# Attention pairs one and two steps further apart, routing on fp32r and VectorE, weights in quarters, four output buffers

**Profiler page.** The page is one execution under the profiler, slowest core; times in us unless marked ns, Lnnn a source line. Parts: engine busy times, 40 slices in busy tenths (PEclk is TensorE's granted clock), DMA queues, the critical chain, the costliest instruction groups (busy, mean ns, idle before and its releaser), DMA issues.

```text
span 684.8 us, 11443 instructions
## 1 busy us (share of the span) xinstructions
PE 645.7 (94%) x3430; PEld 520.8 (76%) x3431; DVE 272.8 (40%) x603; ACT 261.8 (38%) x505; POOL 112.9 (16%) x253
## 2 busy tenths in 40 slices
PE   8799997977899999999999999999999999999994
PEld 7566665666688888888788888888888888888883
DVE  5567774754444645545642631113111112211110
ACT  2567664722446656465743621113211113211112
POOL 3025552562000000000220400001300001000002
PEclk9989998987899999999999999999999999999997
DMA  8954564216647466675692310000300000000001
GB/s 260 349 179 140 149 212 156 85 59 217 216 162 275 165 225 233 186 247 180 214 357 88 109 32 0 1 0 16 107 0 0 0 0 34 27 0 0 0 0 61
DMA packets 36023, 81.17 MB, mean 119 GB/s; under 512 B 2656, under 2 KB 14048, under 8 KB 35616
## 3 DMA queue, kind: packets, MB, share of 16 engines
q0 software_dynamic: 13296, 55.35, 23.2%
q1 hardware_dynamic: 22128, 24.49, 11.8%
q10 hardware_dynamic: 576, 1.05, 0.4%
HBM read 65.37 MB, written 15.51 MB: 118 GB/s over the span
## 4 chain that ended last, share of the span: by engine, by line
PE 82%; DMA 5%; DVE 4%; issue 4%; ACT 2%; POOL 2%; POOLq 0%; ACTq 0%; DVEq 0%; SPq 0%
PE wide L642 14%; PE wide L643 14%; PE wide L644 14%; PE bank L642 8%; PE bank L644 8%; PE bank L643 8%; PE bank L565 4%; PE bank L579 3%; PE wide L591 2%; DMA v_own<-v_in 2%; PE wide L548 2%; PE wide L670 1%; DMA raw<-wab_in 1%; DVE score L1010 1%; PE wide L615 1%
## 5 line engine op out<-in xcount | busy, mean ns | idle before, releaser
L642 PE MATMUL wide<-ffn_xT,wbuf 128*128 128x512 f32 x288 | 112.0, 389 | 0.0
L643 PE MATMUL wide<-ffn_xT,wbuf 128*128 128x512 f32 x288 | 112.0, 389 | 0.0
L644 PE MATMUL wide<-ffn_xT,wbuf 128*128 128x512 f32 x288 | 112.0, 389 | 0.0
L1155 DVE TENSOR_TENSOR prod<-wide,a_sb 128x512 f32<-128x512 f32 x36 | 24.9, 691 | 194.2 <-ACT a_sb L864 194.2
L1110 DVE TENSOR_TENSOR wbuf<-raw,wbuf 128x2048 f32 (+1 forms) x36 | 80.9, 2288 | 34.1 <-ACT wbuf L793 34.1
L864 ACT ACTIVATE a_sb<-wide 128x512 f32<-128x512 f32 x36 | 21.5, 597 | 188.3 <-PE wide L644 188.3
L793 ACT ACTIVATE wbuf<-raw 128x2048 f32 (+1 forms) x36 | 66.8, 1906 | 15.1 <-issue 7.4
L753 ACT ACTIVATE prob<-score,negmax 128x256 f32<-128x256 f32 x96 | 48.2, 503 | 57.7 <-DVE negmax L1010 56.5
L643 PEld LDWEIGHTS wide<-ffn_xT,wbuf 128*128 128x128 f32 x288 | 54.1, 188 | 11.3
L642 PEld LDWEIGHTS wide<-ffn_xT,wbuf 128*128 128x128 f32 x288 | 54.1, 188 | 11.2
L644 PEld LDWEIGHTS wide<-ffn_xT,wbuf 128*128 128x128 f32 x288 | 54.1, 188 | 11.2
(11 more groups left out here) (165 smaller groups left out, 1072.5 us busy)
## 6 DMA issues: line engine op xcount, KB each, us to landing
raw<-w_in POOLq DMA_DIRECT2D x16, 2048.0 KB, 9.8
raw<-wab_in POOLq DMA_DIRECT2D x3, 2048.0 KB, 9.3
k_sb<-k_in SPq DMA_DIRECT2D x12, 448.0 KB, 4.1
slot_x<-x_sorted SPq DMA_DIRECT2D x17, 257.0 KB, 2.7
y_sorted<-slot_y SPq DMA_DIRECT2D x16, 257.0 KB, 6.4
q_sb<-q_in SPq DMA_DIRECT2D x12, 256.0 KB, 3.0
v_own<-v_in SPq DMA_DIRECT2D x12, 256.0 KB, 3.0
v_win<-v_in SPq DMA_DIRECT2D x12, 192.0 KB, 2.6
```

The source lines that it names most:

```text
L642: nc.tensor.matmul(out, left[0], right[0], start=first, stop=False)
L643: nc.tensor.matmul(out, left[0], right[1], start=False, stop=False)
L644: return nc.tensor.matmul(out, left[1], right[0], start=False, stop=last)
L1155: V.tensor_tensor(prod[:, f % 2, :], ab_ps[f % 2][1], a_sb[:], ALU.mult).then_inc(s_g, 1)
```

**Old kernel.**

- time, median of 3: 681.59 us (681.23 to 687.24)
- the profiled execution: 686.94 us, its span 684.8 us
- busy in the span: TensorE 645.7 (94%), VectorE 272.8 (40%), ScalarE 261.8 (38%), GpSimd 112.9 (16%)
- TensorE busy, 0 to 150 us / 150 to 180 us: 130.5 us / 22.6 us
- granted clock, 30 to 60 / 60 to 90 / 90 to 120 / 150 to 180 us: 0.89 / 1.00 / 0.89 / 0.78
- low half of a weight piece, VectorE, 128x2048 (L1110): 2288 ns
- rank products L602 / L603 of the 11th tile, TensorE: 0.39 / 0.37 us
- third output copy after the second, last chunk: 2.71 us in the chain, on a store

**Computes.**

```python
# inputs float32: q, k, v (2, 8, 768, 64); n_global 8, n_local 96
scores = q @ k.T / sqrt(64)                      # per batch and head
bias = -slope[h] * where(is_global & ~is_local, n_local, abs(rel))
scores = where(is_global | is_local, scores + bias, -1e9)   # is_local: 0 <= rel < n_local
a = exp(scores - scores.max(-1)); a /= a.sum(-1) + 1e-9
x = (a @ v), heads joined                        # (1536, 512)

logits = x @ w_gate                              # 8 experts, one is chosen (first maximum)
e = argmax(logits, 1)
p = exp(logits - max); p /= p.sum(-1) + 1e-9
g = sigmoid(x @ w_output_gate)
y = p[e] * g[e] * (relu(x @ w1[e]) @ w2[e])      # w1 (8, 512, 1024), w2 (8, 1024, 512)

out = ((y @ w_a) * (y @ w_b)) @ w_out            # w_a, w_b (512, 1536), w_out (1536, 512)
```

**Modification.**

- The transposes of a pair are made two steps after its scores and the product with the values three steps after (one and two before); `score`, `prob` and `negmax` hold 8 heads, not 4. The other parts of a tile move by one or two steps.
- `lower`, `ones`, `chosen` and `chosen_sum` go into the rank products as fp32r. `chosen_sum` starts at the first row of each expert's region, so that a rank is already a position.
- The position and the weight of a row are picked by VectorE (one instruction each with a sum), which had been a longer chain on GpSimd; ScalarE's router exponential waits for the shifted logits, not for the choice.
- The low halves of the first expert's weights are made by VectorE, one part of 512 columns at a time, not by GpSimd in runs of eight parts of 256.
- Pieces 0, 1 and 2 of the weights are loaded in four quarters each, spread over the tiles. The zero fill of `y_sorted` is 256 KB a tile from the queue of the tile loads, not two large transfers at the start.
- The number of slots is read into registers before the first slot, and the step for slot 1 stands outside the loop.
- The output has four buffers, not two.

```diff
+                  at("out_sb2", [P, DM], F32, 128 * KB), at("out_sb3", [P, DM], F32, 130 * KB)]
 
         att = 64 * KB
         q_sb = at("q_sb", [P, 2, PAIRS, P], F32, att)
...
+        negmax = at("negmax", [P, 8], F32, att + 63 * KB)
         rowsum = at("rowsum", [P, 2, H], F32, att + 63 * KB + 64)
...
-        LAG_T, LAG_PV = 1, 2
-
-        LAG_DEN, LAG_COPY, LAG_LOGIT, LAG_CHOICE, LAG_X, LAG_RANK, LAG_REXP, LAG_FACTS, LAG_WEIGHT = 5, 5, 6, 7, 9, 9, 9, 10, 11
...
+
+        def turned(j):
+
+            return (j - 2,)
+
+        def valued(j):
+
+            return (j - 3,)
+
+        LAG_DEN, LAG_COPY, LAG_LOGIT, LAG_CHOICE, LAG_X, LAG_REXP, LAG_RANK = 6, 7, 7, 8, 10, 9, 11
...
+        HIGH_AT, LOW_AT = (1, 3, 5, 6), (2, 4, 6, 7)
+
+        def first_part(b, it, start, i):
+
+            if b == 0:
+                return (0, 3 * it - 3 + i) if not start and i < 3 else None
+            if start:
+                return (0, 6 + i) if i < 2 else None
+            return 1, 4 * (it - T // 4 - 1) + i
...
+            def fill_slot(s):
...
+                sp.dma_start(y_sorted[bass.ds(s * P, P), :], zeros[:]).then_inc(s_fill, 16)
...
+                    if b:
+                        fill_slot(E + QT - 2 + par)
...
+                        if b == 0 and par == 0:
+                            sp.wait_ge(s_const, 6)
+                        fill_slot(E + b * QT + 2 * it + par - 2)
+            for s in range(E + T - 2, MAX_SLOTS):
+                fill_slot(s)
+            sp.wait_ge(s_fill, 16 * (MAX_SLOTS - E))
...
+            G.tensor_copy(chosen_sum[:, 0, :], c_start[:]).then_inc(s_const, 1)
+            G.tensor_copy(ones_r[:], ones[:]).then_inc(s_const, 1)
+            pool.wait_ge(s_const, 8)
+            G.tensor_copy(lower_r[:], lower[:]).then_inc(s_const, 1)
...
+            def load_quarter(n, i):
+                src = piece_source(n)
+                k = src.shape[1] // 4
+                o = i * (HALF // 4)
+                pool.dma_start(raw[:, n % 2, o:o + HALF // 4].rearrange("p (k n) -> p k n", k=k),
+                               src[:, i * k:(i + 1) * k, :]).then_inc(s_raw[n % 2], 16)
...
-            load_piece(0)
-
-
-            pool.wait_ge(s_const, 7)
-            middle = (E + MAX_SLOTS) // 2
-            for par, (t0, t1) in enumerate(((E, middle), (middle, MAX_SLOTS))):
-                pool.dma_start(y_sorted[t0 * P:t1 * P, :].rearrange("(t p) n -> p t n", p=P),
-                               zeros[:].unsqueeze(1).broadcast_to([P, t1 - t0, ROW])).then_inc(s_scat[par], 16)
-            pool.wait_ge(s_pv, PAIRS + 1)
-            load_piece(1)
+            for i in range(4):
+                if i:
+                    pool.wait_ge(s_qkdone, 2 * i)
+                load_quarter(0, i)
...
-                pool.wait_ge(s_choice, tt + 1)
-                pool.wait_ge(s_rankc, tt + 1)
                 pool.wait_ge(s_rexp, tt + 1)
-                G.tensor_tensor(f[:, 1, :], f[:, 1, :], c_region[:], ALU.add).then_inc(s_place, 1)
-                pool.wait_ge(s_place, 6 * tt + 1)
-                G.tensor_tensor(f[:, 3:6, :], f[:, 0:3, :],
-                                chosen[:, par, :].unsqueeze(1).broadcast_to([P, 3, E]), ALU.mult).then_inc(s_place, 1)
-                pool.wait_ge(s_place, 6 * tt + 2)
-                G.tensor_tensor(sums[:, :, 0:4], f[:, 2:6, 0:4], f[:, 2:6, 4:8], ALU.add).then_inc(s_place, 1)
-                pool.wait_ge(s_place, 6 * tt + 3)
-                G.tensor_tensor(sums[:, :, 4:6], sums[:, :, 0:2], sums[:, :, 2:4], ALU.add).then_inc(s_place, 1)
-                pool.wait_ge(s_place, 6 * tt + 4)
-                G.tensor_tensor(sums[:, :, 6:7], sums[:, :, 4:5], sums[:, :, 5:6], ALU.add).then_inc(s_place, 1)
-                pool.wait_ge(s_place, 6 * tt + 5)
+                G.tensor_tensor(sums[:, 0, 0:4], f[:, 2, 0:4], f[:, 2, 4:8], ALU.add).then_inc(s_place, 1)
+                pool.wait_ge(s_place, 4 * tt + 1)
+                G.tensor_tensor(sums[:, 0, 4:6], sums[:, 0, 0:2], sums[:, 0, 2:4], ALU.add).then_inc(s_place, 1)
+                pool.wait_ge(s_place, 4 * tt + 2)
+                G.tensor_tensor(sums[:, 0, 6:7], sums[:, 0, 4:5], sums[:, 0, 5:6], ALU.add).then_inc(s_place, 1)
+                pool.wait_ge(s_place, 4 * tt + 3)
...
-                G.tensor_scalar(denom[:, par, 0:1], sums[:, 1, 6:7], 1.0, denom[:, par, 1:2], ALU.add,
+                G.tensor_scalar(denoms[:, par, :], f[:, 0, :], 1.0, denom[:, par, 1:2], ALU.add,
                                 ALU.mult).then_inc(s_rden, 1)
-                G.tensor_copy(posi[:, par:par + 1], sums[:, 2, 6:7])
...
+                pool.wait_ge(s_x, tt + 1)
...
                 pool.wait_ge(s_numbered, tt + 1)
-                pool.wait_ge(s_rinv, tt + 1)
-                G.tensor_tensor(x_cur[:, par, DM:DM + 1], sums[:, 3, 6:7], denom[:, par, 1:2],
-                                ALU.mult).then_inc(s_weight, 1)
                 pool.wait_ge(s_weight, tt + 1)
+                pool.wait_ge(s_pos, tt + 1)
...
-            def low_parts(b, it):
...
-                for i in range(PARTS):
-                    part = number_of_part(b, it, i)
-                    pool.wait_ge(s_first_hi[b], part + 1)
-                    o = bass.ds(part * FIRST_PART, FIRST_PART)
-                    G.tensor_tensor(wbuf[:, 0, b, 1, o], raw[:, b, o], wbuf[:, 0, b, 0, o].bitcast(F32),
-                                    ALU.subtract).then_inc(s_first_lo[b], 1)
...
+            for it in range(T // 2):
                 for par in range(2):
-                    if not first or par:
+                    if it or par:
                         send(2 * it + par - 1, 1 - par)
+                    if 1 <= it <= T // 4 - 1:
+                        load_quarter(1, 2 * (it - 1) + par)
+                    elif it > T // 4:
+                        if it == T // 4 + 1 and par == 0:
+                            pool.wait_ge(s_first_lo[0], FIRST_PARTS)
+                        load_quarter(2, 2 * (it - T // 4 - 1) + par)
                     place(2 * it + par, par)
-                    if b is not None and par == 0:
-                        low_parts(b, it)
...
+                    in_=out_sb[t % CT][:], in_offset=None).then_inc(s_out[t % CT], 16)
...
-                    if behind(j, LAG_T, first, tail):
-                        w, jw = u - LAG_T, j - LAG_T
...
-                        pe.wait_ge(s_exp, 2 * w + 2)
...
-                    if behind(j, LAG_PV, first, tail):
...
-                        pe.wait_ge(s_pc[jw % 2], PAIRS * it + jw // 2 + 1)
...
-                        nc.tensor.matmul(rank_ps, lower[:], chosen[:, par, :], start=True, stop=False)
-                        nc.tensor.matmul(rank_ps, ones[:], chosen_sum[:, par, :], start=False, stop=True).then_inc(s_rank, 1)
+                        nc.tensor.matmul(rank_ps, lower_r[:], chosen[:, par, :], start=True, stop=False)
+                        nc.tensor.matmul(rank_ps, ones_r[:], chosen_sum[:, par, :], start=False, stop=True).then_inc(s_rank, 1)
...
+                    for jw in turned(j):
+                        if there(jw, first, tail):
...
+                            pe.wait_ge(s_exp, 2 * (BODY * it + jw) + 2)
...
+                    for jw in valued(j):
...
+                            c, par = jw % PAIRS, (jw // PAIRS) % 2
+                            pe.wait_ge(s_pc[jw % 2], PAIRS * it + jw // 2 + 1)
...
             slot_up(0, 0)
             transpose_x(1)
             transpose_h(0)
-            n = pe.value_load(table[0:1, 2 * SLOTS:2 * SLOTS + 1], min_val=E, max_val=MAX_SLOTS)
-            with pe.Fori(1, MAX_SLOTS) as s:
+            slot_up(1, second)
+            transpose_x(2)
+            slot_down(0, 0)
+            transpose_h(1)
+            with pe.Fori(2, MAX_SLOTS) as s:
...
+                    t = tile_at(j, LAG_COPY, first, tail)
+                    if t is not None:
+                        tt = 2 * it + t
+                        act.wait_ge(s_pv, PAIRS * tt + PAIRS)
+                        if not first or t:
+                            act.wait_ge(s_lg, tt)
+                        nc.scalar.activation(oT[:].rearrange("p k n -> p (k n)"), o_ps[t % 2], ACT.Copy).then_inc(s_oc1, 1)
+                    for jw in turned(j):
+                        if jw % 2 == 0 and there(jw, first, tail):
+                            w = BODY * it + jw
+                            act.wait_ge(s_pT, w + 1)
+                            if not first or jw >= 2:
...
-                        act.wait_ge(s_choice, 2 * it + t + 1)
+                        act.wait_ge(s_pick, 5 * (2 * it + t) + 2)
...
+                    for i in range(4):
+                        part = None if tail or j != HIGH_AT[i] else first_part(b, it, start, i)
+                        if part is not None:
+                            m, index = part
+                            act.wait_ge(s_raw[m], 64)
+                            o = bass.ds(index * FIRST_PART, FIRST_PART)
```

(121 more changed lines are left out.)

110 lines of the change are left out of this document (51 added, 59 removed).

**Estimate beforehand.** TensorE was taken to set the first stage's pace, with waits for values costing more and a serial end. Gains of 11 + 4 + 3 + 2 + 1 = 21 us take 681.6 to about 661 us, between 650 and 673 us.

**Outcome.** Faster: a run takes 2.6% less time than it did.

The changed kernel takes 664.82 us (664.09 to 667.78, 4 runs), the kernel before 681.42 us (681.23 to 687.24, 4 runs): a ratio of 0.9744, with an interval of 0.9713 to 0.9776, which is 17.4 us (15.3 to 19.6) less. The two profiled executions are 22.1 us apart in span (684.8 and 662.7), because the one of before, at 686.94 us, lies 5.5 us above its kernel's median; of what the traces show as gained, some 5 us belong to that execution and not to the change.

The account below looks back on a forecast made before the run.

Parts of the forecast that it names:

- The waits: First stage: TensorE's two waits for a tile's values, 7.21 and 8.83 us; spreading the transfers takes 11 of 16 us.
- the clock: First stage: scores run at half speed behind the waits for values; 4 of some 6 us lost that way were expected back.
- The end of the stage: Serial path to the last scatter: about 5 us taken off, 2 given back by one more step of lag, 3 us gained.
- the extra step: End of the first stage: one more step of lag was expected to give back 2 us.
- Low halves off GpSimd: First stage: this leaves the path to the last scatter; VectorE takes over eight us and comes near 26 of 30 us.
- The steps: Within a first-stage step little is left to gain: cheaper rank products, but more VectorE work; nothing counted.
- Later values: First stage: later values load makes TensorE wait 1.5 us in each of ten tiles; with other losses 688 us; slower chance 0.06.
- The number of slots: After the first slot: the 2.03 us of reading this number leave the chain, 2 us gained.
- the output buffers: Last stores: four of them save about 1 us.

**Why the prediction was right, and where its terms were off.**

The prediction was 661 us, between 650 and 673, with 0.84 for faster; measured were 664.82 us, 17.4 us less by the ratio, where the sum had 21. That the sum came so near is in part luck: the forecast had 15 us for the spread transfers and 6 us for all the rest, and the timed runs give 6 to 7 us for the first and, by difference, about 11 us for the second.

**The main cause** is the part of the change that spreads the transfers: three weight pieces in quarters and the zero fill at 256 KB a tile. It is the largest part that was measured by itself, but not the larger half of the gain. Put into the old kernel alone it took 6.4 us off (ratio 0.9906, interval 0.9869 to 0.9944), and taken out of the new one alone it gave some 7 us back (0.9847 against 0.9744). In the traces it makes the whole gain of the first stage's steps: from the first scores to the last ones they took 127.7 us before, 116.5 us with the whole change and 116.5 us with the spread transfers alone; with all else changed and the transfers whole, 124.8 us. The rest of the change gains elsewhere. Against the kernel with the spread transfers alone, the change's end of the stage is 4.3 us shorter (30.4 to 26.1 us), its slots 3.1 us (199.7 to 196.6 us), its last stage 1.6 us (315.7 to 314.1 us). The Trainium skill, in "DMA: Bandwidth & Descriptors", section "Issuing engines are not separate DMA queues", says that transfers started by different engines run on the same 16 DMA engines and interleave; the trace agrees: the 256 KB of values, 3.0 us in the median, took 7.21 and 8.83 us in the chain where a 2 MB piece or the bulk fill from another engine's queue was under way. Other loads of the tiles, from the same queue, were under way then too.

**The waits (forecast 11 of 16 us) and the clock (4 us).** The mechanism was right, the first size wrong: it read two transfer times in the chain, 7.21 and 8.83 us, as idle time of TensorE. For the first part of each TensorE still had transposes and products to do; it stood idle 7.1 us before the change and 0.8 us after, so 6.3 us and not 11. The clock gave 5.2 us (granted 0.95 over the steps before, 0.99 after), one more than forecast. Together 11.5, not 15 us, in these two traces, and 6 to 7 us by the timed runs, as the profiled execution of before was 5.5 us above its median. This is the term that is most off. With the waits for the values and half of the slow time taken off, the steps had 113.8 us before, 115.2 us with the spread transfers alone and 114.0 us with the whole change, so nothing else is needed to account for this stage.

**The end of the stage (forecast 3 us).** From the last scores to the first slot's product it took 28.5 us and takes 26.1 us, 2.4 less, but the forecast got there by other terms. The last scatter starts 14.2 us after the last scores (126.0 to 140.2) and not 19.6 us (138.7 to 158.3): 5.4 us gained, where the forecast had 5 less 2 for the extra step. Then the transfers took 3.0 us longer, by something not forecast at all: the scatter now starts when the 2 MB of zeros that fill up the experts' regions are being written, and takes 5.49 us, not 3.99, with the slot load at 4.27 us, not 2.76. With those writes moved behind the slot load the two were 4.05 and 2.62 us again, so the collision is shown. What it cost is less than its 3.0 us: TensorE makes 80 products that nobody reads between the last rank and the first slot, some 11 us of them, and after the change it waited only 0.8 us for the slot behind them (3.2 us before). With the writes moved the load landed while these products still ran, and the end of the stage was no shorter: 28.3 us, as ScalarE also issued four of the moved writes ahead of its copy of the slot. That kernel was 1.6% slower than the change: the moved writes took 9.09 us beside a weight piece and held up the second slot, and its slots took 205.4 us against 196.6 us.

**Low halves off GpSimd.** Put back there alone, they lengthened the end of the stage by 4.1 us and shortened the steps by 3.6 us (3.4 us without the waits for values and the low clock), in one trace each, and the time could not be told from the change's (ratio 0.9813, interval 0.9736 to 0.9890). Moving them was a trade and no gain that the runs can show. The forecast had VectorE near 26 of 30 us with them; between 60 and 90 us it was busy for 23.75 us.

**The steps (forecast nothing).** This held as a sum, but as a cancellation. With the transposes and values one step earlier again the changed kernel was 1.5% slower (0.9890) and its steps took 124.7 us, 8.2 us more. With low halves on GpSimd the same edit cost 7.7 us (120.6 against 112.9), so the later steps do not merely pay for a busier VectorE. Without the waits for values and the low clock the two figures are 10.3 and 7.1 us, so a busier VectorE may make the lag worth more. With the old lag TensorE's products waited 11.1 us for VectorE's maxima and its picking of the positions, not 5.2 us, and 2.0 us for exponentials. Part of the 8 us is the order of ScalarE's work, which the change had fitted to the new lag: the old kernel with the spread transfers, old lags, old order and GpSimd's low halves had 116.5 us, and the changed kernel with GpSimd's low halves 112.9 us, so lags, order, fp32r ranks and VectorE's picking are worth some 4 us together, and VectorE's low halves take about as much back; 3 us are also what a single trace can be off by, as one more kernel with unchanged steps had 119.3 us. How much of it is the lag alone, with the old order, was not tried.

**Later values (the feared way to slower).** One step's notice was enough: in the change's trace TensorE waited 0.8 us in all for values, twice. It varies: with the writes of zeros moved behind the slot load it was 3.1 us in four waits, with the low halves on GpSimd 2.3 us in four. None comes near the feared 1.5 us in each of ten tiles.

**The number of slots (forecast 2 us) and the output buffers (forecast 1 us).** The pause of 2.03 us after the first slot became 0.37 us, a gain of 1.7 us. The slots as a whole are 5.3 us shorter; 3.2 us of that is TensorE's busy time at a clock of 0.99 and not 0.97. Whether the pause brought the lower clock is open: the kernel with the spread transfers alone had a pause of 2.02 us and full clock behind it. The last stage went from 315.6 to 314.1 us, 1.6 us: the third output copy had waited for a store to land. The old last stage, with two buffers, took 315.7 us in the kernel with only the spread transfers; the changed kernel with whole weight pieces, and so with four buffers, had 314.0 us.

**What to carry to other kernels.**

A transfer in the chain of waits is not idle time: before it is put into a sum, read in the waits view how long the engine that needs it really stood still, and add what the low clock behind the wait costs. A large background transfer that is issued when small urgent ones are due costs more than its own length, and cutting it up is cheap; but look at what else becomes due when the path gets shorter, as the shortened path runs into transfers that used to be nearly over, and, here, into filler products that had fitted into a longer wait: when a path is shortened, look on each engine for what it waits for next. Taking work off one engine in a loop where every engine has its turn is a trade, and traces of the same stretch with each part undone show what both sides are worth, once the waits and the clock that differ by chance are taken off.

**What the hardware showed beside this.**

Small VectorE instructions became long beside GpSimd's. With the low halves on GpSimd the pick of the weight (128x8), 168 ns in the median, took up to 1201 ns; with them on VectorE it never took more than 168 ns (lines' own durations: minimum, median, maximum; first with GpSimd's low halves, then the changed kernel):

```profile
L1097 DVE SCALAR_TENSOR_TENSOR picked<-denoms,chosen x12: 166/168/1201, 39.0 to 140.5; 128x8 f32<-128x8 f32 x12
```

```profile
L1088 DVE SCALAR_TENSOR_TENSOR picked<-denoms,chosen x12: 166/167/168, 38.0 to 138.8; 128x8 f32<-128x8 f32 x12
```

The four of nine in the body that took 1.17 us and more each ran beside GpSimd's low halves. Here one starts 0.1 us into the second of three subtractions of 1.24 us each and ends with it (windowed timeline; start, length, what):

```profile
57.49 3.72 POOL L522 TENSOR_TENSOR wbuf<-raw,wbuf 128x512 fp32r<-128x512 f32 x3
58.81 1.20 DVE L1097 SCALAR_TENSOR_TENSOR picked<-denoms,chosen 128x8 f32<-128x8 f32 x1
```

That agrees with the Trainium skill, "SBUF — State Buffer", section "SBUF: two separate sides", by which a VectorE instruction with two SBUF inputs and a GpSimd one that reads SBUF exclude each other for a whole instruction. It also accounts for most of why 9.6 us of low halves added only 3.4 us to VectorE's busy time in the body (85.66 against 89.02 us): nine of these picks took 5.6 us there with the low halves on GpSimd, and 1.5 us without.

The warm-up products before the first scores, 48 of them in both kernels, took 8.40 us in one execution and 6.97 us in another with nothing changed in them. Their pace rose within the row, from 6 or 7 to 11 or 12 in a us, at about 9 us in the one and between 5 and 6 us in the other, although the view gives a granted clock of 1.00 for both stretches. 1.5 us of any comparison of two single traces can come from there.
